# A chunked gated attention ahead of two expert layers: products with the empty state and the last state updates left out, and the orders of all engines changed

**Trace summary.** One profiled execution on the slowest core, in us unless ns is written; L12 is line 12 of the kernel. 1 busy time (PEld: TensorE's weight loads), 2 busy tenths in 40 slices (PEclk: granted clock), 3 DMA queues, 4 the chain that ended last, 5 costly groups with the idle time before them and its releaser, 6 DMA issues. The chain is left out here.

```text
span 978.0 us, 15548 instructions
## 1 busy us (share of the span) xinstructions
PE 941.0 (96%) x5298; PEld 755.4 (77%) x5298; DVE 520.3 (53%) x1603; ACT 320.0 (33%) x514; POOL 178.4 (18%) x213
## 2 busy tenths in 40 slices
PE   3898999999999999999999999999999999999998
PEld 1777889799999777787777777777777778777785
DVE  7778899989663676567555756674011101101010
ACT  7788949794632111121111111111010101001110
POOL 5242343515021100101010101011011000101001
PEclk9789999999999999999999999999999999999999
DMA  6423152313055675778667766697788677977770
GB/s 206 127 74 114 49 178 68 115 50 99 26 188 161 209 264 189 228 246 266 200 204 261 246 210 202 219 268 217 286 267 254 237 250 244 298 235 246 268 238 17
DMA packets 74694, 188.90 MB, mean 193 GB/s; under 512 B 44966, under 2 KB 54669, under 8 KB 64248
## 3 DMA queue, kind: packets, MB, share of 16 engines
q1 hardware_dynamic: 69112, 173.69, 55.7%
q0 software_dynamic: 5504, 14.22, 3.9%
HBM read 169.58 MB, written 20.92 MB: 195 GB/s over the span
## 5 line engine op out<-in xcount | busy, mean ns | idle before, releaser
L2534 PE MATMUL cum<-e_xT,e_w_sb 128*128 128x256 f32 (+1 forms) x1920 | 331.7, 333 | 0.0
L2550 PE MATMUL sc<-e_w_sb,e_hT 128*128 128x384 f32 x992 | 329.3, 487 | 0.0
L2534 PEld LDWEIGHTS cum<-e_xT,e_w_sb 128*128 128x128 f32 x1920 | 299.2, 191 | 34.1
L2550 PEld LDWEIGHTS sc<-e_w_sb,e_hT 128*128 128x128 f32 x992 | 186.2, 190 | 119.0
L2361 ACT ACTIVATE e_hT<-cum 128x512 f32<-128x512 f32 x124 | 74.0, 597 | 400.1 <-PE cum L2534 400.1
L2418 DVE CUSTOM_DVE_ANT_0 e_product<-e_xs_sb,e_gwb 128x384 f32<-128x384 f32 x279 | 135.8, 554 | 0.0
L2483 DVE SCALAR_TENSOR_TENSOR e_xs_sb<-sc,e_xs_sb 128x384 f32<-128x384 f32 x31 | 19.0, 614 | 197.9 <-PE sc L2550 197.8
L2492 POOL DMA_INDIRECT rows_dram<-e_xs_sb,e_slot x31 | 34.4, 1108 | 298.4 <-DVE e_slot L2455 295.1
L2498 POOL DMA_INDIRECT out_x<-e_xs_sb,e_token x31 | 30.5, 983 | 276.5 <-DVE e_xs_sb L2483 195.1
L1757 PE MATMUL yp<-state_in,qkT 96*128 96x96 f32 x384 | 75.8, 280 | 1.3 <-DVE prob L1280 1.3
L1759 PE MATMUL yp<-v_in,prob 128*128 128x96 f32 x384 | 76.2, 281 | 0.0
(11 more groups left out here) (290 smaller groups left out, 919.4 us busy)
## 6 DMA issues: line engine op xcount, KB each, us to landing
e_w_sb<-in_moe_w SPq DMA_DIRECT2D x80, 1536.0 KB, 7.3
a_in<-in_a SPq DMA_DIRECT2D x24, 384.0 KB, 3.6
qk_in<-in_qk SPq DMA_DIRECT2D x24, 384.0 KB, 3.6
e_xq<-rows_dram SPq DMA_DIRECT2D x88, 96.0 KB, 5.9
e_xs_sb<-rows_dram SPq DMA_DIRECT2D x31, 193.0 KB, 6.1
v_in<-in_v SPq DMA_DIRECT2D x24, 192.0 KB, 2.6
rows_dram<-filler SPq DMA_DIRECT2D x20, 193.0 KB, 2.6
e_xq<-rows_dram SPq DMA_DIRECT2D x72, 48.0 KB, 5.5
```

The source lines that it names most:

```text
L2534: last = nc.tensor.matmul(hp[:, i % 2, (f % w) * n * P:(f % w + 1) * n * P], w1_sb[:, k % 2, c, f * P:(f + 1) * P], xT[:, k % 2, c, 0:n * ...
L2550: last = nc.tensor.matmul(yp[g % 2], hT[:, f, t * P:(t + 1) * P], w2_sb[:, k % 2, f, :], start=(f == 0), stop=(f == KF - 1))
```

**Starting point.**

| what | value |
|---|---|
| time, median of 3 runs | 974.7 us (972.54 to 976.87) |
| the profiled execution's own time | 979.88 us |
| its span in the trace | 978.0 us |
| TensorE busy, matmuls | 941.0 us, 96% of the span, 5298 instructions |
| TensorE weight loads | 755.4 us, 77% |
| VectorE busy | 520.3 us, 53% |
| ScalarE busy | 320.0 us, 33% |
| GpSimd busy | 178.4 us, 18% |
| products with the state (line 1757) | 75.8 us busy, 384 records |
| products with the masked scores (line 1759) | 76.2 us busy, 384 records |
| state updates (line 1776) | 39.7 us busy, 384 records |
| first expert product starts | 319.4 us |

**Computes.**

```python
# batch 4, heads 8, seq 768, head_dim 48
S_re = np.zeros((B, H, D, D)); S_im = np.zeros((B, H, D, D))
for t in range(S):
    ar, ai = a_re_n[:, :, t, :, None], a_im_n[:, :, t, :, None]
    new_re = ar * S_re - ai * S_im
    new_im = ar * S_im + ai * S_re
    kv = np.einsum('bhd,bhe->bhde', k[:, :, t], v[:, :, t])
    S_re, S_im = new_re + kv, new_im
    y[:, :, t] = np.einsum('bhd,bhde->bhe', q[:, :, t], S_re)
# x = y as 3072 tokens of 384
# layer 1: expert = argmax(x @ w_gate + modality_bias[modality_id]);
#          out = gate * (relu(x @ w1[e]) @ w2[e])        (w1: 384 x 1024)
# layer 2: the same for tokens with x @ w_skip > 0, added to x; others stay x
```

**Change tried.** In chunk 0 `outputs` leaves out the product with `state_in` and starts the sum with the product of the masked scores. The calls `updates(5, b)` of TensorE and `update(5, b)` of VectorE, for the four batches of the last chunk, are gone. Waits that counted up to those last updates now end at the last chunk but one. The lists of calls of all five engines are in another order. The diff is cut to the code that changed and to the removed and moved calls at both ends of TensorE's list, with a few of VectorE's; the lists of the other engines and the middle of these hold the same calls as before in another order.

```diff
 def turn_k(c, b):
             if n > 3:
-                dve.wait_ge(u_full, n - 3)
+                dve.wait_ge(u_full, min(n - 3, B * (NCH - 1)))
                 dve.wait_ge(tp_full, 4 * (n - 3))
...
 def outputs(c, b, i):
             for h in range(4 * i, 4 * i + 4):
                 cols = slice(h * D, h * D + STREAM)
-                nc.tensor.matmul(yp[:, cols], qkT[:, n % 2, 0, h, :],
-                                 state_in[:, b, h:h + 2, :].rearrange("p h d -> p (h d)"), start=True, stop=False)
+                if c:
+                    nc.tensor.matmul(yp[:, cols], qkT[:, n % 2, 0, h, :],
+                                     state_in[:, b, h:h + 2, :].rearrange("p h d -> p (h d)"), start=True, stop=False)
                 last = nc.tensor.matmul(yp[:, cols], prob[:, n % 2, h, :],
-                                        v_in[:, b, h:h + 2, :].rearrange("p h d -> p (h d)"), start=False, stop=True)
+                                        v_in[:, b, h:h + 2, :].rearrange("p h d -> p (h d)"), start=(c == 0), stop=True)
...
 def updates(c, b):
             if c and b == B - 1:
                 pe.wait_ge(ranks_read, c)
-                if c >= NCH - 2:
-                    pe.wait_ge(table.counted, c - NCH + 3)
+                if c == NCH - 2:
+                    pe.wait_ge(table.counted, 1)
...
 def gate_logits(c, b):
             pe.wait_ge(xT_ready, n)
-            pe.wait_ge(state_ready, min(n + 1, B * NCH))
+            pe.wait_ge(state_ready, min(n + 1, B * (NCH - 1)))
...
 # TensorE's list, its beginning
         sum_angles(0, 1)
-        pe.wait_ge(pads_ready, 3)
-        updates(0, 0)
...
         transpose(0, 0, 0)
         transpose(0, 0, 1)
+        pe.wait_ge(pads_ready, 3)
+        updates(0, 0)
         sum_logs(0, 1)
         scores(0, 0, 0)
         transpose(0, 0, 2)
         transpose(0, 0, 3)
+        sum_angles(0, 3)
         scores(0, 0, 1)
-        sum_angles(0, 2)
-        sum_angles(0, 3)
-        updates(0, 1)
         outputs(0, 0, 0)
         outputs(0, 0, 1)
         transpose(0, 1, 0)
+        updates(0, 1)
         transpose(0, 1, 1)
...
 # TensorE's list, the last chunk
-        updates(5, 0)
...
-        updates(5, 1)
...
         gate_logits(5, 0)
         transpose(5, 2, 1)
-        updates(5, 2)
+        outputs(5, 1, 1)
         scores(5, 2, 0)
...
         gate_logits(5, 1)
         transpose(5, 3, 1)
-        updates(5, 3)
+        outputs(5, 2, 1)
         transpose(5, 3, 2)
+        transpose(5, 3, 3)
         scores(5, 3, 0)
-        transpose(5, 3, 3)
-        outputs(5, 2, 1)
+        transpose_x(5, 2)
         scores(5, 3, 1)
-        transpose_x(5, 2)
         outputs(5, 3, 0)
...
 # VectorE's list
-        update(5, 0)
...
-        update(5, 1)
...
-        update(5, 2)
...
-        update(5, 3)
```

More of the change, by code:

```diff
@@ L570, in sp_program @@
         load_gates(5, 1)
+        load_carry(4)
         load_qk(4, 0)
[L572 to L573 removed]
         load_first(3)
         load_qk(4, 1)
+        load_v(3, 2)
+        load_last(3)
+        load_gates(5, 2)
+        load_v(3, 3)
+        load_qk(4, 2)
         load_gates(5, 3)
[L577 to L579 removed]
+        load_qk(4, 3)
         load_carry(5)
@@ L1036, in act_program @@
         keep_x(2, 1)
-        copy_out(2, 2, 0)
+        capped(4, 0)
+        copy_x(2, 0)
+        logarithms(4, 2)
+        epsilon(4, 2)
+        gate_sums(1)
+        copy_out(2, 2, 0)
+        nc.scalar.preload_act_table_set("trig_and_small")
+        angle(4, 0)
+        copy_out(2, 2, 1)
+        fold(3, 2)
+        copy_x(2, 1)
+        nc.scalar.preload_act_table_set("natural_log_exp_and_others")
         growth(3, 0)
         growth(3, 1)
-        gate_sums(1)
         shrinkage(3, 0)
[L1042 to L1050, removed]
-        capped(4, 2)
[L1052 to L1056, removed]
+        copy_out(2, 3, 0)
+        growth(3, 2)
+        shrinkage(3, 1)
+        shrinkage(3, 2)
+        capped(4, 2)
         copy_out(2, 3, 1)
         growth(3, 3)
-        shrinkage(3, 2)
         shrinkage(3, 3)
         nc.scalar.preload_act_table_set("trig_and_small")
+        cosine(3, 2)
+        sine(3, 2)
+        keep_x(2, 2)
+        copy_x(2, 2)
+        square(5, 0)
+        copy_out(3, 0, 0)
         angle(4, 2)
         keep_x(2, 3)
-        copy_x(2, 2)
-        copy_out(3, 0, 0)
-        square(5, 0)
         nc.scalar.preload_act_table_set("natural_log_exp_and_others")
+        logarithms(5, 0)
+        capped(5, 0)
+        copy_out(3, 0, 1)
+        epsilon(5, 0)
         factors(3)
-        copy_out(3, 0, 1)
+        copy_x(2, 3)
+        square(5, 2)
         fold(4, 0)
+        copy_out(3, 1, 0)
         nc.scalar.preload_act_table_set("trig_and_small")
         cosine(4, 0)
-        copy_x(2, 3)
         fold(4, 2)
@@ L1427, in dve_program @@
         turn_k(1, 0)
+        carry_on(2, 0)
+        read_ends(1)
+        carry_on(2, 2)
+        take_decays(1)
         weigh_k(1, 1)
[L1429 to L1434, removed]
         turns(2, 0)
         factor(1)
+        mask(1, 0, 0)
         mask(1, 0, 1)
-        turn_q(1, 2)
         turns(2, 2)
-        mask(1, 1, 0)
-        weigh_q(1, 3)
         update(1, 0)
-        turn_q(1, 3)
+        turn_k(1, 1)
         logits(0, 3)
         route_best(0)
-        mask(1, 1, 1)
         route_class(0)
         route_before(0)
+        update(1, 1)
+        mask(1, 1, 0)
         weigh_k(1, 2)
+        turn_q(1, 2)
+        weigh_q(1, 3)
+        turn_q(1, 3)
+        mask(1, 1, 1)
+        weigh_q(2, 0)
         route_gate(0)
-        update(1, 1)
-        weigh_q(2, 0)
         turn_k(1, 2)
-        invert(3, 0)
-        tangent(3, 0)
         logits(1, 0)
         weigh_k(1, 3)
+        invert(3, 0)
+        update(1, 2)
+        tangent(3, 0)
+        turn_q(2, 0)
         mask(1, 2, 0)
+        mask(1, 2, 1)
+        logits(1, 1)
+        weigh_q(2, 1)
         turn_k(1, 3)
         weigh_k(2, 0)
-        update(1, 2)
-        mask(1, 2, 1)
-        turn_q(2, 0)
-        logits(1, 1)
-        weigh_q(2, 1)
+        route_ranks(0)
+        route_slot(0)
         invert(3, 2)
+        update(1, 3)
         mask(1, 3, 0)
@@ L1502, in dve_program @@
         route_class(1)
-        route_gate(1)
-        weigh_k(3, 0)
         update(2, 1)
         route_before(1)
-        mask(2, 2, 0)
-        logits(2, 0)
-        weigh_q(3, 0)
+        logits(2, 0)
+        route_gate(1)
+        turns(3, 2)
+        update(2, 2)
+        carry_on(4, 0)
+        weigh_q(3, 0)
+        route_ranks(1)
+        route_slot(1)
+        mask(2, 2, 0)
+        weigh_k(3, 0)
+        logits(2, 1)
+        turn_q(3, 0)
+        weigh_q(3, 1)
+        turn_q(3, 1)
+        weigh_q(3, 2)
+        turn_k(3, 0)
         mask(2, 2, 1)
-        turn_k(3, 0)
-        turn_q(3, 0)
-        carry_on(4, 0)
+        mask(2, 3, 0)
+        weigh_k(3, 1)
+        update(2, 3)
         invert(4, 2)
+        mask(2, 3, 1)
         tangent(4, 2)
-        weigh_k(3, 1)
-        mask(2, 3, 0)
-        update(2, 2)
-        mask(2, 3, 1)
-        weigh_q(3, 1)
+        read_ends(3)
+        logits(2, 2)
         turn_k(3, 1)
         weigh_k(3, 2)
-        turn_q(3, 1)
-        read_ends(3)
-        weigh_q(3, 2)
-        route_ranks(1)
-        route_slot(1)
-        logits(2, 1)
         carry_on(4, 2)
+        mask(3, 0, 0)
+        turn_q(3, 2)
         take_decays(3)
-        update(2, 3)
-        turn_q(3, 2)
+        weigh_q(3, 3)
+        turn_k(3, 2)
         turns(4, 0)
+        mask(3, 0, 1)
         factor(3)
-        mask(3, 0, 0)
-        logits(2, 2)
+        weigh_k(3, 3)
         turns(4, 2)
         update(3, 0)
-        mask(3, 0, 1)
-        weigh_q(3, 3)
+        mask(3, 1, 0)
         invert(5, 0)
-        mask(3, 1, 0)
         tangent(5, 0)
+        turn_q(3, 3)
+        mask(3, 1, 1)
+        weigh_q(4, 0)
         logits(2, 3)
@@ L1607, in dve_program @@
         weigh_k(5, 1)
+        update(4, 2)
         turn_k(5, 1)
-        route_ranks(3)
-        route_slot(3)
-        first_choice()
-        mask(4, 2, 1)
-        mask(4, 3, 0)
+        mask(4, 2, 0)
+        weigh_q(5, 0)
         weigh_k(5, 2)
-        logits(4, 1)
-        weigh_q(5, 0)
         turn_q(5, 0)
-        update(4, 3)
         weigh_q(5, 1)
         turn_q(5, 1)
+        weigh_q(5, 2)
+        route_ranks(3)
+        logits(4, 1)
+        route_slot(3)
+        mask(4, 2, 1)
+        first_choice()
+        update(4, 3)
         turn_k(5, 2)
-        weigh_q(5, 2)
+        mask(4, 3, 0)
+        weigh_k(5, 3)
         mask(4, 3, 1)
-        weigh_k(5, 3)
+        read_ends(5)
         turn_q(5, 2)
-        logits(4, 2)
-        weigh_q(5, 3)
-        read_ends(5)
-        mask(5, 0, 0)
-        take_decays(5)
-        factor(5)
+        take_decays(5)
+        weigh_q(5, 3)
+        factor(5)
+        mask(5, 0, 0)
+        mask(5, 0, 1)
+        logits(4, 2)
         turn_k(5, 3)
-        mask(5, 0, 1)
-        update(5, 0)
         logits(4, 3)
```

(113 more changed lines are left out.)

397 lines of the change are left out of this document (188 added, 209 removed).

**After the run.** Faster: a run takes 0.55% less time than it did.

| | before | changed |
|---|---|---|
| time, median of 12 runs each | 974.48 us (972.41 to 977.16) | 969.21 us (968.43 to 970.17) |
| ratio | | 0.9945, 95% interval 0.993 to 0.9959 |
| span of the profiled execution | 978.0 us | 967.0 us |
| TensorE busy in it | 941.0 us | 926.5 us |
| first expert product starts | 319.4 us | 308.4 us |

The change is 5.3 us faster, where 15 were forecast. The spans differ by 11.0 us, more than the medians: the profiled execution of before is one of its long ones (its own time is 979.88 us).

What follows compares the result with a forecast made beforehand. TensorE's work was taken to set the pace from 200 us on, with VectorE limiting what chunk 0 returns. Of 20.6 us removed (14.3 products, 9 counted; 6.3 updates; orders zero), 15 us off 974.7 gave 959.5 us, between 952 and 967.

Steps and rivals of the forecast that it cites:

- 20.6 us of TensorE's work removed: Full sum of TensorE's removed work: 14.3 us of empty-state products in chunk 0 and 6.3 us of last-chunk state updates.
- The sum is 14.3 us: Chunk 0: the 32 products with the empty state, 64 TensorE records, take 14.3 us, summed from profile records.
- I count 9 of the 14.3 us: Chunk 0: of the removed products' 14.3 us, 9 come back, as an earlier TensorE waits for VectorE in places.
- VectorE is 93% busy until 200 us: Chunk 0 and after: VectorE's busy share, given as why TensorE, earlier by 14 us, would wait in places.
- Four batches are 6.3 us, all in a stretch where TensorE is full: Last chunk: four state updates at 1.57 us each on TensorE, 6.3 us; the VectorE additions cost no time of their own.
- The new orders may win back one or two us or lose as much; I count zero: Reordered call lists: one or two us of TensorE's idle time won or lost, counted as zero.
- the expert phase moved as a block: Behind about 320 us only expert products, TensorE never idle: an earlier start brings the end forward by as much.
- the direction: Whole kernel: faster by over 0.5% at chance 0.94, within 0.5% at 0.04, slower at 0.02.

**Why the prediction was wrong.**

**Main cause.** The forecast was 959.5 us: 20.6 us of TensorE's work removed, 15 of it to come back. The measured time is 969.21 us, 5.3 us off 974.48. These 5.3 us are the last chunk: from the end of chunk 4 to the first expert product it took 41.4 us and takes 36.1. Ahead of it nothing came back at the medians, because in the first chunk TensorE waited for others and did not set the pace: with the 32 products with the empty state left out alone, and the order kept, the kernel took 973.79 us against 974.44, 0.65 us less. In the new orders the same removal is worth 7.3 us, but those orders cost as much ahead of the last chunk as long as the products are there.

**"The sum is 14.3 us" for these products was mis-sized.** It adds up the busy time of one line, in which a product is busy 0.39 us at full clock; but the next product starts 0.22 us behind it. From start to start the 32 products took 8.8 us in the profiled execution, 8 of them at half clock, and 7.1 us all at full clock. The updates were 5.5 us in the same way and not 6.3. In all 8.8 + 5.5 = 14.3 us of TensorE's time left it and not 20.6 (the same figure by chance as the mis-sized term), and the whole engine was indeed 14.5 us less busy (941.0 and 926.5 us). The 9 us that were to come back of the products are more than they took.

**"I count 9 of the 14.3 us" is the step that failed.** It rested on TensorE's busy share in 25 to 75 us (43.4 of 50 us) and on VectorE as the engine it would wait for in places. In the order of the kernel before (the old orders) 0.65 us came back.

- The amount of VectorE's work was not what held it. With copies in place of the reciprocals from chunk 1 on, VectorE had 13.5 us less work between 25 and 75 us, and the kernel took 971.33 us against 972.67; at equal clock 1.7 us less. Leaving out the products in that kernel as well gave 972.70 us, no gain at the medians and 1 to 2 us in single runs at equal clock, where a TensorE that set the pace would have given 7 to 9. The forecast also said that VectorE is 93% busy until 200 us; that is its share from 125 to 200 us, and from 25 to 200 us it is 87%.
- ScalarE is on the path. In the first batch of chunk 0, at full clock, TensorE was 1.56 us earlier without the products, and ScalarE, at work without a gap, began the copy of q and k 0.28 us earlier; TensorE waited 2.46 us for it in place of 1.19. Six copies that nobody reads, 6.2 us in all, put into ScalarE's list in chunk 0 made the kernel 5.3 us slower (976.76 against 971.45), 3.6 to 3.7 of them at equal clock, and TensorE's wait for the copy of q and k ahead of the scores grew from 3.9 to 5.9 us. Taking work off ScalarE was tried only by giving it to VectorE, which came with new waits (982.14 us), so that less work on ScalarE would give time back was not shown. What held each of the later batches stays open too: in the same pair of traces TensorE's wait for VectorE's mask ahead of the outputs grew from 1.4 to 2.5 us, and the clock between 50 and 100 us was 0.93 without the products and 1.00 with them.
- The forecast did not look at ScalarE's column, which stood at 21.97 of 25 us in 50 to 75 us of the kernel before and at 23.63 of 25, the fourth pair of numbers, in the 25 us behind 100:

```profile
100.00:125.00 25.00, 24.42 (x206) 22.17 (x205) 22.53 (x40) 23.63 (x32) 6.61 (x6) 1.00 0.29 92
```

**"Four batches are 6.3 us, all in a stretch where TensorE is full" missed what a full TensorE hid.** With the updates alone left out and the order kept, the kernel took 972.67 us, 1.8 us less, and the last chunk was 1.9 us shorter, against 5.5 us of updates. The updates had filled TensorE's waits for ScalarE's copies of q and k: in their place stood waits of 1.10, 1.19 and 0.9 us. A full TensorE was in part a well-ordered TensorE. The removal became worth 5.3 us only because the new orders put other work there: moving four calls, the second halves of the outputs of two batches and the copies behind them, won 1.3 us of the last chunk, and the rest of the new orders 2.0 us more. Of the three waits 0.3 us is left.

**"The new orders may win back one or two us or lose as much; I count zero" was too small on both sides.** Both removals in the old orders took 971.45 us, so the new orders are worth 2.2 us at the end: 39.4 - 36.1 = 3.3 us in the last chunk, less 1.1 us ahead of it. With the products put back into the changed kernel it took 976.55 us, no better than the kernel before, and 3.9 us slower than the old orders with the same work (972.67), though its last chunk is 3.4 us shorter. So with the products the new orders cost 7.3 us ahead of the last chunk, and in these orders the products are worth 7.3 us (4.9 at equal clock), most of their time. What a removal is worth here depends on the orders: 1.2 us in the old ones and 7.3 in the new ones, both without the last updates.

**The clock gave part of the gain back; the forecast left it out.** TensorE's granted clock falls to half speed in short stretches before 100 us, where TensorE waits for other engines, and how long they are differs from run to run: in the profiled executions 23.9 us before and 17.1 us in the changed kernel, none at all in one run of the kernel without the last updates. The kernel before took 972.1 us at a mean granted clock of 1.000 and 979.9 us at 0.988. The page "TensorE: Matmul & The Clock Gate" of the Trainium skill, section "Part 1: The HAM clock gate", says that the clock has only the two levels and that activity is what releases the lower one. The trace of the kernel before agrees on the levels: 0.50 from 36 to 50 us and 1.00 from 53 to 56 us. On the activity it agrees in so far as TensorE was busy 4.63 of the 7.7 us up to 35.7, where the clock fell, and 6.48 of the 6.5 us up to 52.8, where it rose. Runs of the old orders with the products had a mean clock of 0.9949 (before, 81 runs); with the products left out they had 0.9932 (10 runs) and, with the updates gone too, 0.9928 (12). The changed kernel had 0.9918, and all its 12 runs lie between 0.990 and 0.993. At 0.993 it is 8.0 us faster than before, at the medians 5.3. The 2.7 us between the two are put down to the clock by this sorting of the runs alone, and two runs of before at 0.995 took 978.0 us, off the trend. That the removed work lowered the clock is likely from these means but not shown by itself: the changed kernel with the products put back had an even lower one, 0.9892, so the new orders seem to lower it as well.

**Right:** the expert phase moved as a block (649.1 us from its first product's start to its last in both traces), so what starts it earlier ends the kernel earlier by as much; and the direction.

**What to carry to other kernels.**

Where several engines are above 80% in the same stretch, a removal on one of them is worth what a run shows and not its busy time, and what it can be worth is bounded by the time from start to start, which is less than the busy time where records overlap (here 8.8 and 14.3 us); the column to read first is that of the engine that the others wait for, here ScalarE's copies out of PSUM. When work is taken out of a fixed order, look at what stood on the other side of it: if it filled the time of a hand-over, the removal pays only when something else is moved there. And when the runs of a kernel spread by 8 us, sort them by granted clock before a gain of 5 us is explained.

**What the runs showed of the hardware.**

- Products of 128x96 on TensorE overlap: at full clock one is busy for 0.39 us and the next starts 0.22 us behind its start, at half clock 0.63 and 0.43 us. A sum of busy times over one of two alternating lines comes out at 1.5 to 1.8 times the time that its products occupy.
- In one program the time of single executions goes from 972 to 980 us with the granted clock of the first 100 us, apart from two runs that took 978.0 us at 0.995. The changed kernel has runs from 968.4 to 970.2 us at a clock of 0.990 to 0.993, so its time hardly follows the clock there.
- Kernels that differ only in chunk 0 keep their distance exactly once TensorE is full: with the six ScalarE copies the mark `keep_x` of batch 0 lies 4.79 us later in chunk 3, and 4.79 us later in chunk 5.
- A table load of ScalarE took 1.28 us, and the function behind it started 0.02 us after its end:

```profile
55.27 1.28 ACT L937 ACT_TABLE_LOAD   x1
56.57 0.84 ACT L798 ACTIVATE theta<-theta 128x768 f32<-128x768 f32 x1
```

These are two lines of ScalarE's timeline in the kernel with both removals in the old orders.
